# Expert h turned by VectorE blocks and a DMA exchange through DRAM, with the up product two tiles ahead

**Profiler page.** The page is one execution under the profiler, slowest core; times in us unless marked ns, Lnnn a source line. Parts: engine busy times, 40 slices in busy tenths (PEclk is TensorE's granted clock), DMA queues, the critical chain, the costliest instruction groups (busy, mean ns, idle before and its releaser), DMA issues.

```text
span 1019.2 us, 17541 instructions
## 1 busy us (share of the span) xinstructions
PE 1009.2 (99%) x5742; PEld 835.5 (82%) x5743; DVE 596.2 (58%) x1339; ACT 283.9 (28%) x491; POOL 119.5 (12%) x108
## 2 busy tenths in 40 slices
PE   8999999999999999999999999999999999999998
PEld 6898888888888888888888888887888888888886
DVE  4455432667577747774777688676644535454642
ACT  3544332221221122112211212132434333333431
POOL 5781000000000000000000000001211221111211
PEclk9999999999999999999999999999999999999999
DMA  9999600511151133104210433012753425254311
GB/s 361 377 328 327 162 1 0 119 48 42 59 107 42 42 79 88 52 32 110 66 52 22 119 130 124 22 42 73 269 192 122 163 92 170 76 186 146 120 36 38
DMA packets 56042, 118.13 MB, mean 116 GB/s; under 512 B 8997, under 2 KB 23781, under 8 KB 55472
## 3 DMA queue, kind: packets, MB, share of 16 engines
q1 hardware_dynamic: 51200, 103.40, 32.3%
q0 software_dynamic: 4480, 13.91, 4.1%
q10 hardware_dynamic: 304, 0.09, 0.0%
HBM read 100.57 MB, written 17.61 MB: 116 GB/s over the span
## 4 chain that ended last, share of the span: by engine, by line
PE 96%; DMA 2%; DVE 1%; POOL 0%; SPq 0%; issue 0%; ACT 0%; DVEq 0%; POOLq 0%
PE bank L1074 38%; PE bank L1102 19%; PE bank L1440 15%; PE bank L1464 15%; PE bank L1448 2%; DMA rows<-in_steps 2%; PE bank L594 1%; PE bank L564 1%; PE bank L673 1%; PE bank L608 1%; DVE probs L522 1%; PE bank L576 1%; POOL q_dec L460 0%; SPq L384 0%; PE bank L1139 0%
## 5 line engine op out<-in xcount | busy, mean ns | idle before, releaser
L1006 DVE SCALAR_TENSOR_TENSOR products<-y_sb,gate_row 128x512 f32<-128x512 f32 x320 | 221.0, 691 | 13.0 <-ACT y_sb L824 2.9
L1074 PE MATMUL bank<-x_hi,wab_hi 128*128 128x512 f32 x576 | 224.2, 389 | 0.2 <-issue 0.2
L1074 PE MATMUL bank<-x_hi,wab_lo 128*128 128x512 f32 x576 | 224.1, 389 | 0.0
L1074 PE MATMUL bank<-x_lo,wab_hi 128*128 128x512 f32 x576 | 224.1, 389 | 0.0
L1440 PE MATMUL bank<-w,xe 128*128 (+1 forms) x648 | 158.9, 399 | 0.2 <-issue 0.2
L1440 PEld LDWEIGHTS bank<-w,xe 128*128 128x128 f32 x648 | 119.3, 188 | 27.9 <-issue 1.5
L1020 DVE TENSOR_TENSOR g_sb<-bank,b_sb 128x512 f32<-128x512 f32 x72 | 49.7, 691 | 139.0 <-PE bank L1074 139.0
L1074 PEld LDWEIGHTS bank<-x_hi,wab_hi 128*128 128x128 f32 x576 | 108.1, 188 | 22.8 <-issue 0.4
L1074 PEld LDWEIGHTS bank<-x_hi,wab_lo 128*128 128x128 f32 x576 | 108.1, 188 | 22.5
L1074 PEld LDWEIGHTS bank<-x_lo,wab_hi 128*128 128x128 f32 x576 | 108.1, 188 | 22.4
L1102 PE MATMUL bank<-wo_hi,g_hi 128*128 128x512 f32 x288 | 112.9, 392 | 0.0
(11 more groups left out here) (179 smaller groups left out, 1063.5 us busy)
## 6 DMA issues: line engine op xcount, KB each, us to landing
raw<-in_w SPq DMA_DIRECT2D x64, 512.0 KB, 5.9
gate_row<-xT_dram SPq DMA_DIRECT2D x80, 256.0 KB, 3.2
rows<-in_steps SPq DMA_DIRECT2D x20, 768.0 KB, 7.6
rows<-in_steps SPq DMA_DIRECT2D x24, 256.0 KB, 8.4
wab_raw<-in_weights SPq DMA_DIRECT2D x24, 256.0 KB, 9.4
x_rows<-y_sb SPq DMA_DIRECT2D x6, 1024.0 KB, 8.6
xT_dram<-x_all SPq DMA_DIRECT2D x4, 1024.0 KB, 14.1
x_raw<-xT_dram SPq DMA_DIRECT2D x16, 256.0 KB, 8.2
```

Of the source, the lines that this page charges most:

```text
L1006: nc.vector.scalar_tensor_tensor(products, y_sb[:, t], 1.0, gate_row[e % GATE_SLOTS], ALU.mult, ALU.mult, accum_out=L3[:, t, e:e + 1]).the ...
L1074: ins = nc.tensor.matmul(to, wab(w, f, j), x[s][:, k, :], start=(k == 0 and m == 0), stop=(k == KD - 1 and m == 2))
```

**Timings so far.**

- time, median of three runs: 1021.75 us
- the profiled execution: its span: 1019.2 us
- TensorE matmul busy: 1009.2 us (99%)
- VectorE busy: 596.2 us (58%)
- ScalarE busy: 283.9 us (28%)
- GpSimd busy: 119.5 us (12%)
- DMA, mean over the span: 116 GB/s, 118.13 MB
- chain that ended last: TensorE 96%, DMA 2%, VectorE 1%

**Reference program.**

```python
e_idx = np.argmax(x @ w_gate, axis=1)
for e in range(E):
    mask = e_idx == e
    h = np.maximum(x[mask] @ w1[e], 0.0)      # the up product, 512 -> 1024
    ye = h @ w2[e]                            # the down product, 1024 -> 512
    out[mask] = gate_w[mask, None] * eom[mask, e, None] * ye
```

**Change tried.** From tile 3 on `h` is no longer turned by TensorE. VectorE turns the 32x32 blocks of each PSUM bank of h into `turned` (`turn_h`); ScalarE's queue writes `turned` to DRAM (`move_out`) and reads it back with the blocks exchanged between the four groups of 32 partitions (`move_in`, four DMAs into `swapped`). ScalarE then takes the ReLU and rounds it to `hT_hi`, VectorE takes `hT_lo` as max(swapped, 0) - hT_hi. `hT_hi`, `hT_lo`, `turned` and `swapped` have one copy each, the DRAM blocks two. TensorE's order becomes up of tile i+2, x_T of tile i+3, down of tile i. Tiles 0 to 2 are as before. The rows are gathered one tile earlier.

```diff
+    blocks = [nc.dram_tensor(f"blocks{s}", (MOVED * Q, QP, DM), F32, kind="Internal").ap() for s in range(2)]
...
+    turned = place("turned", (P, MOVED, DM))
+    swapped = place("swapped", (P, MOVED, P, Q))
...
+    def by_block(a):
+        return a.rearrange("p t k -> p k t")
...
 (act_experts)
+        def high_moved(i, high=hT_hi):
+            act.wait_ge(swapped_in, (i - 2) * Q * 16)
+            for o in range(2):
+                if high is hT_hi:
+                    act.wait_ge(ye_done, i)
+                nc.scalar.activation(high[:, Q * o:Q * o + Q], by_block(swapped[:, o]), ACT.Relu).then_inc(hT_hi_done, 1)
+        def move_out(i, s):
+            act.wait_ge(h_turned, 2 * (i - 2))
+            act.dma_start(blocks[s].rearrange("(o t) j c -> (t j) o c", o=MOVED), turned).then_inc(turned_out, 16)
+        def move_in(i, s):
+            act.wait_ge(turned_out, (i - 2) * 16)
+            act.wait_ge(hT_lo_done, 2 * i)
+            for q in range(Q):
+                act.dma_start(swapped[q * QP:(q + 1) * QP].rearrange("p o (t i) k -> p (o t) (i k)", i=QP),
+                              blocks[s].rearrange("a j (q c) -> q j a c", q=Q)[q]).then_inc(swapped_in, 16)
...
+        def tile(i, s):
+            high_moved(i)
+            move_in(i + 1, 1 - s)
+            next_w1(i + 2)
+            new_w2(i + 1)
+            move_out(i + 2, s)
...
+        high_moved(later * 2 + 3)
+        move_in(later * 2 + 4, 0)
+        high_moved(later * 2 + 4, hT_last[0])
 (dve_experts)
+        def low_moved(i, hT=(hT_hi, hT_lo)):
+            high, low = hT
+            for o in range(2):
+                dve.wait_ge(hT_hi_done, 2 * i + o + 1)
+                nc.vector.scalar_tensor_tensor(low[:, Q * o:Q * o + Q], by_block(swapped[:, o]), 0.0,
+                                               high[:, Q * o:Q * o + Q].bitcast(F32),
+                                               ALU.max, ALU.subtract).then_inc(hT_lo_done, 1)
+        def in_blocks(a):
+            return a.rearrange("p (k q j) -> p q k j", q=Q, j=QP)
+        def out_blocks(a):
+            return a.rearrange("p (q i k) -> p q k i", q=Q, i=QP)
+        def turn_h(i, o):
+            dve.wait_ge(h_done, 2 * i + o + 1)
+            nc.vector.transpose(out_blocks(turned[:, o]), in_blocks(bank[o])).then_inc(h_turned, 1)
...
+        def turn(i, s):
+            if not isinstance(i, int) or i > 3:
+                dve.wait_ge(turned_out, (i - 3) * 16)
+            turn_h(i, 0)
+            next_w1(i)
+            turn_h(i, 1)
+            split_xe(dve, i + 1, 1 - s)
+        def tile(i, s):
+            scale_y(i - 1, 1 - s).then_inc(ye_read, 1)
+            low_moved(i)
+            turn(i + 2, s)
+            new_w2(i + 1)
 (pool_experts)
-                gather(i + 2)
+                gather(i + 3)
 (pe_experts, up)
+                if not isinstance(i, int) or i > 3:
+                    pe.wait_ge(h_turned, 2 * (i - 4) + o + 1)
 (pe_experts)
         def pair(n):
...
-            down(2 * n + 1, 1, before)
-            h_T(2 * n + 2); up(2 * n + 3, 1, odd); x_T(pe, 2 * n + 4, 0, n + 2, bank[4]); down(2 * n + 2, 0, even)
-            h_T(2 * n + 3); up(2 * n + 4, 0, even); x_T(pe, 2 * n + 5, 1, n + 2, bank[4])
+            up(2 * n + 5, 1, odd)
+            x_T(pe, 2 * n + 6, 0, n + 3, bank[4])
+            down(2 * n + 3, 1, before_odd)
+            up(2 * n + 6, 0, even)
+            x_T(pe, 2 * n + 7, 1, n + 3, bank[4])
+            down(2 * n + 4, 0, before_even)
...
-        down(2 * n + 1, 1, run_of(run_before), {KE // 2 + 1: lambda: h_T(2 * n + 2)})
-        down(2 * n + 2, 0, run_of(run_even), {}, hT_last)
+        down(2 * later + 3, 1, run_of(runs_down[0]))
+        down(2 * later + 4, 0, run_of(runs_down[1]), {}, hT_last)
```

More of the change, by code:

```diff
@@ L36 @@
 SLOT_TILES = (NT + FIRST * P + NE * (P - 1)) // P
-COLS = SLOT_TILES + 1
+COLS = SLOT_TILES + 3
 PAIRS_MIN = (NT // P - 1) // 2 + 1
 PAIRS_MAX = (SLOT_TILES - 1) // 2
+Q = 4
+QP = P // Q
+MOVED = 2
 READY = 2
@@ L126, in build @@
     slot_scale = place("slot_scale", (P, COLS))
-    n_before = place("n_before", (P, 1), I32)
+    n_later = place("n_later", (P, 1), I32)
     onehot = place("onehot", (P, TILES, NE))
@@ L220, in build @@
     w2_hi = place("w2_hi", (P, 2 * KE * DM), F32R)
+    h_sb = place("h_sb", (P, FE), where=at[0])
+    turned = place("turned", (P, MOVED, DM))
     assert at[0] <= w_lo_at
@@ L224, in build @@
     w1_hi, w1_lo = w1[:, 0:W1_SPAN + KD * FE], w1[:, KD * FE:]
-    h_sb = place("h_sb", (P, FE))
+    xg1 = place("xg1", (P, ROW))
     hT_hi = place("hT_hi", (P, KE, P), F32R)
@@ L232, in build @@
     hT_lo = place("hT_lo", (P, KE, P), F32R)
-    ye = place("ye", (P, 2, DM))
-    xg1 = place("xg1", (P, ROW))
+    swapped = place("swapped", (P, MOVED, P, Q))
     tile_tab = place("tile_tab", (P, COLS, 4), I32)
@@ L238, in build @@
     idx_last = place("idx_last", (P, 1), I32)
+    ye = place("ye", (P, 2, DM))
     assert at[0] <= yT_sb_at
@@ L662, in build @@
     scale_done, scale_out, scale_kept, rows_asked = sem("scale_done"), sem("scale_out"), sem("scale_kept"), sem("rows_asked")
+    h_turned, turned_out, swapped_in = sem("h_turned"), sem("turned_out"), sem("swapped_in")
     h_done, h_read, hT_done, hT_hi_done, hT_lo_done = sem("h_done"), sem("h_read"), sem("hT_done"), sem("hT_hi_done"), sem("hT_lo_done")
     ye_done, ye_read, ye_free, last_ye = sem("ye_done"), sem("ye_read"), sem("ye_free"), sem("last_ye")
+    def by_block(a):
+        return a.rearrange("p t k -> p k t")
     def x_T(pe, i, s, uses, to):
@@ L1229, in dve_route @@
         link(v.tensor_copy(pair_i, e_end[:, NE - 1:NE]))
-        v.tensor_scalar(n_pairs, pair_i, 1, None, ALU.logical_shift_right)
+        link(v.tensor_scalar(n_pairs, pair_i, 1, None, ALU.logical_shift_right))
+        v.tensor_scalar(n_later, n_pairs, -2, None, ALU.add)
         v.tensor_copy(tile_tab[:, :, 0], tl_e[:, 0:COLS])
@@ L1241, in dve_route @@
         last = dve.value_load(n_pairs[0:1, 0:1], min_val=PAIRS_MIN, max_val=PAIRS_MAX)
-        v.tensor_scalar(n_before, n_pairs, -1, None, ALU.add)
         v.tensor_copy(idx_last, idx_scatter[:, bass.ds(last * 2, 1)]).then_inc(scatter_ready, 1)
@@ L1254, in pairs_of, with later_of @@
         return eng.value_load(n_pairs[0:1, 0:1], min_val=PAIRS_MIN, max_val=PAIRS_MAX)
+    def later_of(eng):
+        return eng.value_load(n_later[0:1, 0:1], min_val=PAIRS_MIN - 2, max_val=PAIRS_MAX - 2)
     def in_pairs(eng, pairs, pair):
@@ L1263, in in_pairs, with in_later_pairs @@
                 pair(m)
+    def in_later_pairs(eng, pairs, pair):
+        with eng.Fori(0, PAIRS_MIN - 2) as n:
+            pair(n)
+        with eng.Fori(PAIRS_MIN - 2, PAIRS_MAX - 2) as n:
+            with eng.If(pairs > n + 2):
+                pair(n)
     def sp_experts(sp):
@@ L1309, in hT_part, with next_w1 @@
                 nc.scalar.copy(high[:, 4 * o:4 * o + 4].rearrange("p k t -> p (k t)"), bank[2 + o]).then_inc(hT_hi_done, 1)
-        def tile(i):
+        def high_moved(i, high=hT_hi):
[13 more added lines that the diff above has]
+                              blocks[s].rearrange("a j (q c) -> q j a c", q=Q)[q]).then_inc(swapped_in, 16)
+        def next_w1(i):
             with act.If(entry(act, i, NEW_NEXT) == 1):
@@ L1314, in tile, with new_w2, pair @@
                 split_w1(act, True, entry(act, i, RUN) + 1)
-            relu(i, False)
+        def new_w2(i):
             with act.If(entry(act, i, NEW_HERE) == 1):
                 split_w2(act, True, entry(act, i, RUN))
[L1319 to L1323, removed]
+        def tile(i, s):
[4 more added lines that the diff above has]
+            move_out(i + 2, s)
+        def pair(n):
+            tile(2 * n + 3, 1)
+            tile(2 * n + 4, 0)
         split_w2(act, True, 0, (3,))
@@ L1334, in act_experts @@
             split_w1(act, True, 1)
-        tile(2)
-        in_pairs(act, pairs, pair)
-        hT_part(pairs * 2, hT_last[0])
+        next_w1(2)
+        relu(2, False)
+        new_w2(2)
+        hT_part(2)
+        next_w1(3)
+        move_out(3, 1)
+        next_w1(4)
+        move_in(3, 1)
+        new_w2(3)
+        move_out(4, 0)
+        in_later_pairs(act, pairs, pair)
+        later = later_of(act)
+        high_moved(later * 2 + 3)
+        move_in(later * 2 + 4, 0)
+        high_moved(later * 2 + 4, hT_last[0])
     def dve_experts(dve):
@@ L1343, in scale_y, with next_w1, new_w2, pair @@
             return nc.vector.tensor_scalar(ye[:, s], bank[5 + s], slot_scale[:, bass.ds(i, 1)], None, ALU.mult)
-        def tile(i, s):
+        def low_moved(i, hT=(hT_hi, hT_lo)):
[12 more added lines that the diff above has]
+            nc.vector.transpose(out_blocks(turned[:, o]), in_blocks(bank[o])).then_inc(h_turned, 1)
+        def next_w1(i):
             with dve.If(entry(dve, i, NEW_NEXT) == 1):
                 split_w1(dve, False, entry(dve, i, RUN) + 1)
-            if not isinstance(i, int):
-                split_xe(dve, i + 1, 1 - s)
```

(64 more changed lines are left out.)

**After the run.** The edit cost 5.3% of the run time.

| | before | after |
|---|---|---|
| median | 1021.94 us (4 runs, 1021.17 to 1022.83) | 1076.26 us (4 runs, 1072.82 to 1079.21) |
| the profiled execution: its span | 1019.2 us | 1071.0 us |
| TensorE matmul busy | 1009.2 us (99%) | 1010.1 us (94%) |
| VectorE busy | 596.2 us (58%) | 662.8 us (62%) |
| mean granted clock of TensorE | 1.000 | 0.974 |

The kernel became slower: the ratio is 1.0527, 95% interval 1.0503 to 1.0551.

A forecast was written before the change was run, and what follows sets the result against it. TensorE was taken to bound the kernel where the change acts. 1021.75 - 19.0 (transposes) + 4 (end) + 2 (tiles with the next expert's weights) = 1008.7 us; predicted 1008 us, range 1002 to 1024.

The forecast's parts named there:

- The gain: Experts, TensorE: eight transposes of h, 0.79 us a tile, leave TensorE for 24 tiles, 19.0 us off the path to the end.
- I take 2 us for tiles in which the next expert's weights share the DMA engines and VectorE: Tiles where the next expert's weights arrive: the exchange, mostly hidden elsewhere, was given 2 us in all.
- h had 20 us for its way: With up two tiles ahead, h has about two tiles, over 20 us, so the exchange is mostly hidden.
- A write was expected to land sooner than 5 to 8 us: Exchange through DRAM: a read should land in 5 to 8 us, the 512 KB write sooner.
- The end: Last downs: the last but one waits about 1.7 us for two passes, the last about 2.3 us for read and passes; 4 us.
- The way to the other side: Late reads or a slow strided block transpose make TensorE wait 2 us in 24 tiles: about 1055 us; slower given 0.11.

**Why the prediction was wrong.**

The prediction was 1008 us, faster by 14 (1002 to 1024); measured were 1076.26 us, slower by 54. The main cause is that the work on a new expert's weights stands in the same two in-order queues as the passes of the exchange. With everything of the exchange kept and only the casts and subtracts of later experts' weights shrunk to 1/32, the kernel took 1017.8 us; with the w1 casts merely moved ahead of the ReLU passes in ScalarE's queue it took 1049.2 us.

**The gain was right.** The prediction took 0.79 us a tile, 19.0 us in all, off TensorE; between changes of expert a tile went from 12.39 to 11.62 us, with no wait, which is 18.5 us for 24 tiles.

**The step that failed is "I take 2 us for tiles in which the next expert's weights share the DMA engines and VectorE".** It measured 39.2 us of waits in six tiles, and about 12 us more in the ups behind them, which ran partly at the lower clock. The prediction checked that h had 20 us for its way, and didn't follow what else stood in the queues that h now passes. In these tiles the up product needed the new w1 and the split xe. VectorE reaches both only after ScalarE's w1 casts, and ScalarE reaches those only after its ReLU passes (which waited for the reads of the exchange at two of the six changes, and for the down before, as hT has one copy, up to 2.0 us at the others), VectorE's low passes (at four of the six behind its w2 subtracts of 4.63 us), four read issues (0.47 us each in the median, 2.86 us for the four before tile 7) and, before tile 7, 1.6 us of its own sequencer's work, mostly table reads. Before the change the same casts stood behind passes out of PSUM, which took 1.07 us for two, and the up behind them did not wait.

Moving the w1 casts ahead of the ReLU passes took the six waits from 39.2 to 17.3 us. With the exchange's passes also walking in storage order they were 7.6 us and the time 1038.9 us, so how much VectorE and ScalarE have to do in such a tile is the second part of the cause.

**The clock had no term.** An up behind a wait took 7.3 to 8.6 instead of 5.76 us: seven of them 14.8 us more in all, and the last down but one 1.6 us more. The granted clock was 0.50 from 766 to 770 us, 0.65 to 773, then 1.00, after some 7 us without matmuls. The Trainium skill, "TensorE: Matmul & The Clock Gate", Part 1, has the clock at either half or full rate, falling when the engine idles; this trace agrees, with matmuls 0.43 us apart against 0.23.

**The first tiles.** A write was expected to land sooner than 5 to 8 us, and its median was 2.8 us. But the first was sent at 723.4 us, while weights were loaded, and took 8.8 us; `turned` (VectorE's result, from which the write is made) has one copy, so tile 4 could not be turned, and the up of tile 5 waited 4.5 us. With a fraction of the exchange's bytes that wait was 2.9 us, with 1/32 of the later weight loads 2.3 us.

**The end was right for one wait and short for the other.** Forecast were 1.7 and 2.3 us, 4 in all; measured were 3.72 and 2.23 us, 5.95 in all. In the first, the two passes were priced at 0.62 and 0.69 us, and took 1.12 and 1.07; in storage order, without the stride of 4 elements, such passes took 0.63 and 0.68. The other part is that ScalarE's sequencer was busy with its own instructions until 1048.15 us, 1.1 us after the down had ended; the prediction had no term for that.

**The sum after the fact.** -18.5 (transposes) + 39.2 (six changes) + 6.2 (tiles 4 and 5) + 6.0 (end) + 16.4 (clock) + 0.7 (a later start of tile 2's up) = +50.0 us of the 51.8 by which the profiled span grew. The other 1.8 us are not placed.

**The way to the other side** that the prediction named, with 1055 us, was reads queued behind the weights, or a block transpose of several times 0.69 us. Each was real in part (the block transpose took 1.10 us, and the reads issued at one change took 7.8 to 9.0 us against a median of 3.5) and neither was the main one: with a fraction of the exchange's bytes the kernel took 1065.8 us, with 1/32 of the later weight loads 1060.5 us, with the passes in storage order 1059.5 us, and each time the six waits kept 77 to 83% of their sum. The reads became the main wait only when the first cause was gone. With the w1 casts first and VectorE's w1 subtracts nearly left out the ups no longer waited, but downs waited up to 7.9 us for reads that landed in up to 15.9 us, and the time was 1053.4 us. With the later weight loads shrunk as well, no DMA of the exchange took over 4.9 us, and the time was 1017.0 us. The reads were issued from ScalarE's queue and the weights from SyncE's. The Trainium skill, "DMA: Bandwidth & Descriptors", section "Issuing engines are not separate DMA queues", says that DMAs of different issuers run on the same 16 engines; these two runs agree.

What stays open: even with the late casts, the w1 subtracts and the weight loads nearly gone the kernel was only about 5 us faster than before, for the first tiles and the end gave back most of the 19 us. Two copies of `turned`, of `swapped` or of hT there were not tried.

**What to carry to other kernels.**

When work moves from the engine that limits to others, write down for each of them the order of its queue in the worst tile (here the one where weights change), and follow every wait that a new item brings to the items behind it. A latency that is hidden in the mean tile says nothing about the tile with the extra work. A wait of some microseconds on TensorE is to be priced with the slow matmuls behind it, here 1.5 to 2.8 us behind each of 4.5 to 6.9 us. And where several causes stand in a row, taking one away shows the next: an edit that doesn't help has not cleared the cause it removes.

**What the runs showed of the hardware.**

- A stride of 4 elements of 4 bytes costs over half again: 128x512 on VectorE's low pass 1079 against 684 ns, on ScalarE's ReLU 1127 against 625, on VectorE's block transpose 1098 against 715 (there the order of the blocks that it reads changed too). The Trainium skill, "SBUF — State Buffer", in the section "Door 1: The DMA port swizzle", says that accesses that each go to a new 16-byte line pay a penalty; these numbers agree.
- A DMA issue on ScalarE's queue occupies it: the read of 32 partitions with 256 pieces of 512 bytes took 0.47 us in the median and up to 1.74 us, so the four of a tile held up what stood behind them for 1.8 to 3.2 us.
- With the later weight loads nearly gone, the exchange's DMAs landed in at most 5.3 us (median 3.3 to 3.4). Issued in the middle of 4 MB of loads from another queue, three of the four reads of 128 KB took 7 to 9 us, and the last, at three changes, 14.0 to 15.9.
- The clock after a short idle: in the last down but one the first matmuls after 3.7 us of waiting started 0.23 us apart, the next eight 0.43, and then 0.23 again, at 1.2 and 2.4 GHz. A wait of 2.2 us before the last down brought no slow matmuls in that run. With the w1 casts first, waits of 2.11, 2.76, 3.13 and 3.53 us were followed by ups of 7.3 to 7.4 us, those of 2.69 and 3.12 us by ups of 5.8 to 5.9.
